# The gate's remainder stays in PSUM, the logits are read mid-step, and the first choice reads its indices at once

**Profile.** One profiled execution on the slowest core, in us unless ns is written; L12 is line 12 of the kernel. 1 busy time (PEld: TensorE's weight loads), 2 busy tenths in 40 slices (PEclk: granted clock), 3 DMA queues, 4 the chain that ended last, 5 costly groups with the idle time before them and its releaser, 6 DMA issues. The chain is left out here.

```text
span 1072.8 us, 19678 instructions
## 1 busy us (share of the span) xinstructions
PE 1004.5 (94%) x6870; PEld 884.4 (82%) x6870; DVE 650.2 (61%) x1622; ACT 506.3 (47%) x1025; POOL 396.5 (37%) x316
## 2 busy tenths in 40 slices
PE   7888843999999999999999999999999999999996
PEld 5667632988988888889888888888888888899995
DVE  5777767557655765577556755675558556752321
ACT  3444420445543555355536552655255635563653
POOL 5666611223432344134423442243324332434233
PEclk9999975999999999999999999999999999999998
DMA  8887833204100410041003100230014000500000
GB/s 311 278 265 254 298 129 108 79 1 158 30 30 0 156 29 29 0 156 29 29 0 124 61 27 2 83 103 6 23 41 145 0 29 2 184 0 31 1 1 30
DMA packets 32757, 87.53 MB, mean 82 GB/s; under 512 B 3280, under 2 KB 3408, under 8 KB 32720
## 3 DMA queue, kind: packets, MB, share of 16 engines
q1 hardware_dynamic: 25424, 68.16, 18.3%
q0 software_dynamic: 3840, 12.59, 3.6%
q10 hardware_dynamic: 3456, 6.29, 1.5%
HBM read 74.44 MB, written 12.58 MB: 81 GB/s over the span
## 5 line engine op out<-in xcount | busy, mean ns | idle before, releaser
L554 PE MATMUL bank<-sb_yTh,sb_w_in_h 128*128 128x384 f32 x512 | 177.0, 346 | 0.0
L556 PE MATMUL bank<-sb_yTh,sb_w_in_l 128*128 128x384 f32 x512 | 172.2, 336 | 0.0
L1223 POOL TENSOR_TENSOR sb_wb0l<-sb_w_out_raw,sb_wb0h 128x512 fp32r<-128x512 f32 x64 | 89.8, 1403 | 222.6 <-ACT sb_wb0h L648 222.6
L555 PE MATMUL bank<-sb_yTl,sb_w_in_h 128*128 128x384 f32 x512 | 171.8, 335 | 0.0
L1223 POOL TENSOR_TENSOR sb_wb1l<-sb_w_out_raw,sb_wb1h 128x512 fp32r<-128x512 f32 x64 | 87.8, 1372 | 144.1 <-ACT sb_wb1h L648 144.0
L1040 DVE SCALAR_TENSOR_TENSOR bank<-bank,sb_h_pos 128x384 f32<-128x384 f32 x128 | 72.2, 564 | 96.1 <-ACT bank L734 93.5
L730 ACT ACTIVATE sb_h_neg<-bank 128x384 f32<-128x384 f32 x128 | 62.7, 490 | 79.3 <-PE bank L556 78.1
L554 PEld LDWEIGHTS bank<-sb_yTh,sb_w_in_h 128*128 128x128 f32 x512 | 96.3, 188 | 3.3
L555 PEld LDWEIGHTS bank<-sb_yTl,sb_w_in_h 128*128 128x128 f32 x512 | 96.3, 188 | 2.4
L556 PEld LDWEIGHTS bank<-sb_yTh,sb_w_in_l 128*128 128x128 f32 x512 | 96.1, 188 | 0.0
L1223 POOL TENSOR_TENSOR sb_wb1l<-sb_w_raw,sb_wb1h 128x512 fp32r<-128x512 f32 x32 | 41.0, 1283 | 105.6 <-ACT sb_wb1h L648 105.6
(11 more groups left out here) (253 smaller groups left out, 2656.2 us busy)
## 6 DMA issues: line engine op xcount, KB each, us to landing
sb_w_raw<-in_moe_w SPq DMA_DIRECT2D x14, 2048.0 KB, 10.4
sb_qk_in<-in_qk SPq DMA_DIRECT2D x24, 512.0 KB, 6.0
sb_kv_in<-in_kv SPq DMA_DIRECT2D x24, 512.0 KB, 4.1
x_rows<-sb_x_out ACTq DMA_DIRECT2D x24, 256.0 KB, 5.2
sb_w_in_raw<-in_w_in SPq DMA_DIRECT2D x16, 256.0 KB, 4.0
sb_w_out_raw<-in_w_out SPq DMA_DIRECT2D x16, 256.0 KB, 6.5
sb_w_raw<-in_moe_w SPq DMA_DIRECT2D x4, 1024.0 KB, 6.3
sb_tables<-in_consts SPq DMA_DIRECT2D x1, 774.0 KB, 4.9
```

Of the source, the lines that this page charges most:

```text
L554: mm(o, high[:, j, :], a[0][:, j, :], start=(j == 0), stop=False)
L555: mm(o, high[:, j, :], a[1][:, j, :], start=False, stop=False)
L556: last = mm(o, low[:, j, :], a[0][:, j, :], start=False, stop=(j == KT - 1))
L1223: gp.tensor_tensor(wb[i % 2][1][:, :], raw, wb[i % 2][0][:, :].bitcast(F32), ALU.subtract).then_inc(wb_lo, 1)
```

**Old kernel.**

| | before |
|---|---|
| time, median of 3 runs | 1074.28 us |
| profiled execution, its own time | 1074.6 us |
| its span | 1072.8 us |
| PE / DVE / ACT / POOL busy | 94% / 61% / 47% / 37% |
| HBM read, written | 74.44 MB, 12.58 MB |

**Computes.**

```python
# q, k, v: (4, 8, 768, 64)
for t in range(S):
    state = gamma * state + einsum('bhd,bhe->bhde', k[:, :, t], v[:, :, t])
    y[:, :, t] = scale * einsum('bhd,bhde->bhe', q[:, :, t], state)
x = y.transpose(0, 2, 1, 3).reshape(B * S, H * D)        # 3072 x 512

logits = x @ w_gate                                       # 3072 x 8
for idx in argsort(-logits.flatten()):
    tok, e = idx // E, idx % E
    if assigned[tok] >= 0 or counts[e] >= N // E: continue
    assigned[tok] = e; counts[e] += 1
for e in range(E):
    mask = assigned == e
    out[mask] = relu(x[mask] @ w1[e]) @ w2[e]             # w1 512 x 1024, w2 1024 x 512

h = out @ w_in                                            # 512 x 2048
return where(h > 0, h, exp(min(h, 0)) - 1) @ w_out        # 2048 x 512
```

**Patch.** In the attention loop the remainder x minus its high part is written back over the attention output in its PSUM bank and no longer to a tile in SBUF. The copy to `x_T` is therefore made first, the middle and low parts are made from the bank, and the next user of the bank waits for the low part. VectorE takes the logits behind the masks and makes the low part last in its step. The wait for `x_ev` in front of the last tile's gate (which uses another bank) moves to the start of the digit search.

In the first choice the one-hots are built from two-byte copies of the row numbers and of the iota table, with the tile index innermost, so that TensorE reads its weights with a stride of six elements. The indices are computed before the expert is closed. Seven dummy matmuls stand where four stood. VectorE waits for the last split of w_in before it makes the low parts of the gathered rows.

```diff
@@ -156,7 +156,6 @@
         x_T = [sb_early(f"x_T{r}", [P, DM]) for r in range(2)]
         x_out = [sb_early(f"x_out{r}", [P, DM]) for r in range(2)]
         x_parts = [[sb_early(f"x_part{r}{z}", [P, KT, P], BF16) for z in "hml"] for r in range(2)]
-        x_rest = sb_early("x_rest", [P, DM])[:, :]
         w_gate_hm = sb_early("w_gate_hm", [P, KT, 2 * E], BF16)
         w_gate_l = sb_early("w_gate_l", [P, KT, E], BF16)
         w_gate_rest = sb_early("w_gate_rest", [P, KT, E])
@@ -222,6 +221,9 @@
         row_in = sb("row_in", [P, TILES])
         payload = sb("payload", [P, TILES, TB], F16)
         onehot = [sb(f"onehot{r}", [P, TPG, P], F16) for r in range(2)]
+        onehot_first = [o[:, :, :].rearrange("p t q -> p (t q)").rearrange("p (q t) -> p q t", t=TPG) for o in onehot]
+        iota_first = o_rows[:, 0, 0:P * TPG // 2].bitcast(F16).rearrange("p (q t) -> p q t", t=TPG)
+        row_h = sb("row_h", [P, TILES], F16)
         idx_f = sb("idx_f", [P, TB])
         idx_next = sb("idx_next", [P, TB], U32)
         idx_cur = sb("idx_cur", [P, TB], U32)
@@ -413,7 +415,7 @@
 
                 pe.wait_ge(kv_ld[n % 3], 16 * (n // 3 + 1))
                 pe.wait_ge(masked, 2 * (n + 1))
-                wait(pe, xt_sb, n - 1)
+                wait(pe, xt_l, n - 1)
                 o, v_in = xT_bank(n), kv_in[n % 3][:, 1, :]
                 if not opens(n):
                     pe.wait_ge(state_ok, states(n))
@@ -439,7 +441,8 @@
 
             def gate(n):
 
-                pe.wait_ge(x_ev, n + 1)
+                if n < TILES - 1:
+                    pe.wait_ge(x_ev, n + 1)
                 high, middle, low = x_parts[n % 2]
                 for part, have in ((high, xt_h), (middle, xt_m)):
                     pe.wait_ge(have, n + 1)
@@ -520,8 +523,10 @@
             def index_group(s, g):
                 pe.wait_ge(payload_ok, s + 1)
                 pe.wait_ge(onehot_ok, s * GROUPS + g + 1)
+                first = isinstance(s, int) and s == 0
                 for t in range(TPG):
-                    last = mm(bank[6][:, 64 + g * TB:64 + g * TB + TB], onehot[g % 2][:, t, :], payload[:, g * TPG + t, :],
+                    which = onehot_first[g % 2][:, :, t] if first else onehot[g % 2][:, t, :]
+                    last = mm(bank[6][:, 64 + g * TB:64 + g * TB + TB], which, payload[:, g * TPG + t, :],
                               start=(t == 0), stop=(t == TPG - 1))
                 last.then_inc(idxp_done, 1)
 
@@ -624,6 +629,7 @@
                     down(g + STEPS - 2 + i, STEPS - 2 + i, i)
 
             pe.wait_ge(init_ok, 2)
+            pe.wait_ge(x_ev, TILES)
             with pe.Fori(0, DIGITS) as n:
                 count(n)
                 spread(n)
@@ -631,7 +637,7 @@
             bases(0)
             for m in range(GROUPS):
                 index_group(0, m)
-            keep_clock(4)
+            keep_clock(7)
             for j in range(KT):
                 transpose_slot(0, 16 * TB, j)
             pe.wait_ge(win_lo, N2)
@@ -656,12 +662,12 @@
             def keep_xT(n):
 
                 wait(act, tr_done, n - 1)
+                copy(x_T[n % 2][:, :], xT_bank(n)[:, :]).then_inc(xt_sb, 1)
+
+            def round_middle(n):
+
                 act.wait_ge(xt_r, n + 1)
-                copy(x_T[n % 2][:, :], xT_bank(n)[:, :]).then_inc(xt_sb, 1)
-
-            def round_middle(n):
-
-                copy(x_parts[n % 2][1].rearrange("p k t -> p (k t)"), x_rest).then_inc(xt_m, 1)
+                copy(x_parts[n % 2][1].rearrange("p k t -> p (k t)"), xT_bank(n)[:, :]).then_inc(xt_m, 1)
 
             def evacuate_x(n):
 
@@ -682,10 +688,10 @@
             for n in range(TILES + 1):
                 if n >= 1:
                     round_high(n - 1)
+                    keep_xT(n - 1)
                 if n >= 2:
                     evacuate_x(n - 2)
                 if n >= 1:
-                    keep_xT(n - 1)
                     round_middle(n - 1)
                 if n >= 2:
                     store_x(n - 2)
@@ -805,15 +811,15 @@
             def take_rest(n):
 
                 dve.wait_ge(xt_h, n + 1)
-                wait(dve, xt_l, n)
+                dve.wait_ge(xt_sb, n + 1)
                 high = x_parts[n % 2][0].rearrange("p k t -> p (k t)")
-                vec.tensor_tensor(x_rest, xT_bank(n)[:, :], high, ALU.subtract).then_inc(xt_r, 1)
+                vec.tensor_tensor(xT_bank(n)[:, :], xT_bank(n)[:, :], high, ALU.subtract).then_inc(xt_r, 1)
 
             def take_low(n):
 
                 dve.wait_ge(xt_m, n + 1)
                 _, middle, low = [part[:, :, :].rearrange("p k t -> p (k t)") for part in x_parts[n % 2]]
-                vec.tensor_tensor(low, x_rest, middle, ALU.subtract).then_inc(xt_l, 1)
+                vec.tensor_tensor(low, xT_bank(n)[:, :], middle, ALU.subtract).then_inc(xt_l, 1)
 
             def mask_scores(n):
 
@@ -843,12 +849,12 @@
                     take_rest(n - 1)
                 if n < TILES - 1:
                     mask_scores(n + 1)
+                if n >= 2:
+                    keep_logits(n - 2)
+                if goes_on(n):
+                    next_state(n)
                 if n >= 1:
                     take_low(n - 1)
-                if goes_on(n):
-                    next_state(n)
-                if n >= 2:
-                    keep_logits(n - 2)
                 if n == 0:
                     dve.wait_ge(gate_ld, 16)
 
@@ -863,6 +869,7 @@
             vec.memset(ones_b[:, :], 1.0)
             vec.memset(ones_h[:, :], 1.0)
             vec.memset(free[:, :], 1.0)
+            vec.tensor_copy(iota_first, const("iota").unsqueeze(2).broadcast_to([P, P, TPG]))
             link(vec.tensor_copy(lower_b[:, :], const("lower")))
             vec.memset(zeros[:, :], 0.0).then_inc(init_ok, 1)
 
@@ -1018,6 +1025,16 @@
                     dve.wait_ge(idxp_done, s * GROUPS + (g - 1))
                 vec.tensor_tensor(onehot[g % 2][:, :, :], const("iota").unsqueeze(1).broadcast_to([P, TPG, P]),
                                   row_in[:, g * TPG:g * TPG + TPG].unsqueeze(2).broadcast_to([P, TPG, P]),
+                                  ALU.is_equal).then_inc(onehot_ok, 1)
+
+            def onehots_first(g):
+
+                if g >= 2:
+                    dve.wait_ge(idxp_done, g - 1)
+                if g == 0:
+                    link(vec.tensor_copy(row_h[:, :], row_in[:, :]))
+                vec.tensor_tensor(onehot_first[g % 2], iota_first,
+                                  row_h[:, g * TPG:g * TPG + TPG].unsqueeze(1).broadcast_to([P, P, TPG]),
                                   ALU.is_equal).then_inc(onehot_ok, 1)
 
             def split_a(i, slot):
@@ -1137,14 +1154,15 @@
             finish_b(0)
             finish_b2(0)
             for m in range(GROUPS):
-                onehots(0, m)
+                onehots_first(m)
+            indices(0)
             close_expert()
-            indices(0)
             begin_stage()
             make_keys()
             masks()
             split_a(0, 0)
             split_a(1, 0)
+            dve.wait_ge(win_lo, N2)
             for j in range(KT):
                 split_slot(0, j)
             dve.sem_inc(od_ev, 1)
```

More of the change, by code:

```diff
@@ L658, in keep_xT @@
                 wait(act, tr_done, n - 1)
-                act.wait_ge(xt_r, n + 1)
                 copy(x_T[n % 2][:, :], xT_bank(n)[:, :]).then_inc(xt_sb, 1)
             def round_middle(n):
-                copy(x_parts[n % 2][1].rearrange("p k t -> p (k t)"), x_rest).then_inc(xt_m, 1)
+                act.wait_ge(xt_r, n + 1)
+                copy(x_parts[n % 2][1].rearrange("p k t -> p (k t)"), xT_bank(n)[:, :]).then_inc(xt_m, 1)
             def evacuate_x(n):
```

**Effect.** Run time went down by 2.4%.

The changed kernel takes 1048.55 us (median of 4 runs, 1048.02 to 1048.65) against 1073.91 us (4 runs of the kernel before). The ratio is 0.9763, 95% interval 0.9746 to 0.978. The profiled execution took 1048.63 us, its span is 1046.8 us, against 1072.8 us before.

The account below looks back on a forecast made before the run. VectorE's logits held TensorE in the attention loop, with TensorE itself the next limit; behind both stretches TensorE is busy nearly always. Savings of 17 + 1.5 + 2.5 = 21 us gave likeliest 1053 us, range 1046 to 1063.

Parts of the forecast that it names:

- 17 us from the attention loop: Attention loop, up to about 142 us: gain of at most 21 us, kept at 17 us because of DMA.
- 1.5 from the choice: End of the first choice: two-byte operands and earlier indices, less the cast and iota table, save net 1.5 us.
- 2.5 from the clock: First choice, gathered rows: seven dummy matmuls bridge the gap, and the first twelve matmuls at full clock save 2.5 us.
- The mechanism: Attention loop: logits right behind the masks and low part from PSUM take about 2.5 us out of the loop.
- the loop's own figure of 21 us: Attention loop: gain of at most 1 us for each of some 21 steps, 21 us.
- charged it with 1.68 us: Attention loop: the low part costs 1680 ns with both inputs in SBUF; the rest's like subtraction from PSUM 689 ns.
- DMA would come to 97% of its engines: Attention loop: DMA, at 0.81 of its engines, would come to 0.97, so 17 us was kept.
- its step of 5.8 us: Attention loop before the change: 19 steps of 5.8 us in 110 us, TensorE standing 1.05 us a step.
- its limit of 4.8 us: Attention loop: the next limit is TensorE itself, 16.61 of 20 us busy, about 4.8 us a step.
- 1.5 predicted: First choice, one-hots at 3.56 us: two-byte operands may save 1.5 us.
- 0.9 predicted: First choice: reading the indices early, ahead of close_expert, may save 0.9 us.
- 1.0 was set aside: First choice: the cast and the new iota table give back about 1.0 us.

**Why the prediction was right.**

The forecast was 1053 us, 1046 to 1063; the kernel takes 1048.55. Its sum was 17 us from the attention loop, 1.5 from the choice and 2.5 from the clock; the traces show 22.5, 1.4 and 2.0. The mechanism was right in the loop; the total of 21 us falls short of the measured 25.4 mainly because the loop's own figure of 21 us had been cut to 17.

**The main cause.** In the kernel before, every step of the attention loop was a closed loop of waits: logits on VectorE, transposes and scores on TensorE, then on VectorE the masks, the low part of x (the last of its three bfloat16 parts), the state, and the next logits. It took 5.65 us on average, and TensorE stood 1.05 us of it. The change put the logits right behind the masks and made the low part cheap, and the loop of waits became shorter than TensorE's own work: 4.63 us a step, TensorE busy 20.00 of 20 us in two windows and never waiting for the logits between 20 and 110 us. The transposes of tile 22 begin at 118.90 us in place of 141.42. With the loop left as it was and only the first choice changed, the kernel took 1071.08 us; the loop is 22.5 of the 25.4 us.

**The low part was rightly named; either remedy nearly suffices.** The prediction charged it with 1.68 us, the mean of every second tile; over all it was 1.52 us. Four kernels, all with ScalarE's new order and the changed first choice, and with the remainder (x minus its high part) in SBUF or in PSUM:

| VectorE's order | remainder in SBUF | remainder in PSUM |
|---|---|---|
| old | 1065.86 us | 1053.74 us |
| new | 1049.70 us | 1048.55 us |

Reading PSUM alone brings 12.1 us, the order alone 16.2 us, both 17.3 us. They don't add up, since each pushes the same loop of waits towards the 4.6 us that TensorE needs. With the new order and the remainder in SBUF the low part took 1.11 us on average in place of 0.69, up to 1.80 us in some steps, and that cost 1.2 us in the whole kernel: outside the loop of waits its duration counted for little.

**What the prediction missed in the loop.** It spoke of VectorE's order and of the low part, and not of ScalarE, which now copies x_T ahead of the remainder. With that alone in the loop (and the waits that go with it), and the first choice's part, the kernel took 1065.86 us, 5.2 us less than 1071.08. In it the low part (both inputs in SBUF) averaged 1.26 us ((14.3 + 10.8) / 20) where it had averaged 1.52 us ((16.8 + 13.6) / 20), and the step was 5.38 us in place of 5.65: both are shorter by 0.26 to 0.27 us. The traces point to GpSimd, though no run isolates it: behind a running GpSimd instruction the low part ends 0.55 us after that instruction, and under the new order GpSimd's split of w_in starts 0.5 us earlier beside it. The Trainium skill, page "SBUF — State Buffer", section "SBUF: two separate sides", states that a VectorE instruction with two SBUF inputs and a GpSimd instruction that reads SBUF exclude each other for the whole instruction, the one that starts second being blocked. By that rule and the 0.69 us that the low part took with GpSimd idle, it would take 1.38 and 1.78 us behind 0.69 and 1.09 us of GpSimd's remaining work; the traces have 1.24 and 1.64 us, which agrees but for 0.14 us. With one input in PSUM it took 0.68 to 0.69 us every time, and GpSimd's multiplication of k by its decay (k_dec) falls from 1278 to 1043 ns.

**The loop's size was cut for a limit that did not bind.** The most that the sum allowed was 21 us, and 4 us were taken off because DMA would come to 97% of its engines. It came to 93 to 96%, at 319 to 336 GB/s, and TensorE waited once for a load, 0.5 us in 90 us. The loads did take longer to land, 6.8 us in place of 5.9 for q and k and 5.7 in place of 3.8 for k and v; with three buffers for each, TensorE still waited no longer than that. The measured 22.5 us is the full difference of the steps, 1.02 us for each of 22. So the prediction's uncut 1 us for each of 21 was right; its step of 5.8 us and its limit of 4.8 us were both 0.15 to 0.2 us too long, which cancels.

**The first choice, term by term.** One-hots from two-byte operands took 2.19 us in place of 3.56, a gain of 1.37 against 1.5 predicted; the indices came 0.59 us behind the last one-hots in place of 1.44, 0.85 against 0.9 predicted. The stretch before the one-hots grew by 0.86 us (with the cast 0.2 and the iota table 0.5) where 1.0 was set aside. The Trainium skill, page "VectorE: DVE Perf Modes", section "What auto-detection actually checks", states that a faster mode needs every tensor 16-bit with a step of one; that agrees with the 556 ns that each of the four one-hot instructions took on average against 951 before, 41% less; no run separates the operand types from the new order of the index.

**The clock was right in sum and half wrong in its reason.** Before, TensorE stood 3.37 us before the gathered rows' transposes, and the granted clock was 0.50 from 187 to 193 us, the lower of its two levels (1.2 GHz). In the changed kernel it reads 1.00 (2.4 GHz) from 161 us on, and from these transposes to the first count (the matmuls that begin the next expert's choice) it took 6.19 us in place of 8.44. The prediction gave 2.5 us to the dummy matmuls that run while the rows are gathered, seven where four stood. With four dummies and all else changed the stretch took 7.26 us, and 7.27 us with the old loop: the three added dummies are worth 1.1 us there (0.8 us in the changed kernel if counted from the gather's start, since with seven the transposes began 0.3 us later behind it). The other 1.2 us came with the same four dummies once the indices were read ahead of closing the expert: the gather began 1.55 us after the first dummy in place of 2.52, the idle time was 2.4 us in place of 3.4, and the clock was back some 3.5 us after the transposes' start in place of 6. In whole times the dummies can't be told: 1048.30 us with four against 1048.55 with seven, and 1072.05 against 1071.08 on the old loop.

Not tried apart: the moved wait for `x_ev` and VectorE's wait for the last split of w_in. Neither shows a gain: the stretch from the transposes of tile 22 to the one-hots, in which the first lies, grew from 32.81 to 33.67 us, and at the second VectorE stood for ScalarE's high parts of the gathered rows both before (3.71 us) and after (2.04 us), not for w_in.

**What to carry to other kernels.**

An engine that stands at the same place in every step is held by a loop of waits; write down the loop's members with their durations, and the gain ends where the next engine's own work per step begins. Here moving the low part out of the loop brought 16.2 us, making it cheap 12.1, and both together 17.3: the second remedy adds little once the first has brought the loop down to that limit. When a profile names the event that ended last before an instruction, check in the program that the instruction waits for it. Before a forecast is cut for a busy DMA, ask whether the loads are awaited by anyone: here 96% busy cost 0.5 us.

**What the runs showed of the hardware.**

- A VectorE subtraction of 128x512 with both inputs in SBUF took 0.69 us with GpSimd idle and up to 1.80 us behind a running GpSimd instruction; with one input in PSUM it took 0.68 to 0.69 us in all 24 cases, also with output back into the same PSUM bank for the remainder (0.70 us).
- A reordering on ScalarE went with a VectorE instruction that was 0.26 us shorter on average, 1.26 us in place of 1.52, without a change to that instruction.
- Weight loads of one-hots with a stride of six two-byte elements took 140 ns, against 104 ns for adjacent ones, both at the lower clock.
- With the same four dummies the granted clock came back about 3.5 us after work resumed in two executions (idle for 2.4 us before) and 6 us after it in a third (idle for 3.4 us).
